# A chunked delta-rule recurrence: each two-head product on the 128x128 TensorE array becomes two products on 64x64 tiles

## The edit

`quad` issued one matmul per pair and term, with 128x128 weights (128x112 for the update) and 96 moving columns. Now it issues two, one for each head: weights 64x64, in rows and columns 0 to 63 or 64 to 127, and the 48 moving columns of the pair alone. The four waits ahead of the quads are each followed by an increment of a new semaphore `passed`, which nobody waits for, as an instruction of its own.

```diff
-                    def quad(b, *terms, rows=128):
+                    def quad(b, *terms):
                         for j in range(QP):
                             for i, (lhs, rhs) in enumerate(terms):
-                                mm = pe.matmul(banks[b][0:rows, j * D:(j + 2) * D], lhs[:, c * PAIRS + b * QP + j, 0:rows],
-                                               rhs[:, b, j:j + 2].rearrange("q p d -> q (p d)"),
-                                               start=(i == 0), stop=(i == len(terms) - 1))
+                                for h in range(2):
+                                    half = slice(h * HALF, (h + 1) * HALF)
+                                    mm = pe.matmul(banks[b][half, j * D:(j + 1) * D], lhs[half, c * PAIRS + b * QP + j, half],
+                                                   rhs[half, b, j], start=(i == 0), stop=(i == len(terms) - 1))
                         return mm
                     for b in range(QUADS):
                         pe.wait_ge(state_ready, turn + b + 1)
+                        pe.sem_inc(passed, 1)
                         quad(b, (k_turned[par], state)).then_inc(resid_done, 1)
...
                     for b in range(QUADS):
                         pe.wait_ge(resid_ready, turn + b + 1)
+                        pe.sem_inc(passed, 1)
                         quad(b, (t_turned, delta)).then_inc(write_done, 1)
...
                     for b in range(QUADS):
                         pe.wait_ge(write_ready, turn + b + 1)
+                        pe.sem_inc(passed, 1)
                         quad(b, (q_turned, state), (gates, delta)).then_inc(y_done, 1)
...
                     for b in range(QUADS):
                         pe.wait_ge(y_ready, turn + b + 1)
-                        quad(b, (k_diag[par], delta), rows=STATE).then_inc(upd_done, 1)
+                        pe.sem_inc(passed, 1)
+                        quad(b, (k_diag[par], delta)).then_inc(upd_done, 1)
```

More of the change, by code:

```diff
@@ L146, in attention @@
         w_loaded = sem("w_loaded")
-        waited = sem("waited")
+        waited, passed = sem("waited"), sem("passed")
         block = ctx.enter_context(nc.Block())
```

## What the kernel has to compute

```python
def _attn_ref(q, k, v, beta):              # B, H, S, D = 4, 8, 768, 48
    k_n = k / (norm(k) + 1e-06)
    state = zeros((B, H, D, D))
    for t in range(S):
        kt, vt, bt = k_n[:, :, t], v[:, :, t], beta[:, :, t, None]
        y[:, :, t] = einsum('bhd,bhde->bhe', q[:, :, t], state)
        v_old = einsum('bhde,bhd->bhe', state, kt)
        state = state + bt[..., None] * einsum('bhd,bhe->bhde', kt, vt - v_old)
    return y
# then _moe_ref (3072 tokens, 384 wide, 8 experts of 1024), then _moe2_ref (3072 tokens, 384 to 1024 to 384)
```

## The kernel as it stood

| | before |
|---|---|
| timed, median of 3 | 2431.81 us (2431.79 to 2432.55) |
| profiled execution, first to last instruction | 2424.5 us |
| mean granted TensorE clock | 0.988 |
| TensorE matmul (PE) busy | 2351.5 us, 97% |
| TensorE weight load (PEld) busy | 2007.9 us, 83% |
| VectorE busy | 775.5 us, 32% |
| ScalarE busy | 558.6 us, 23% |
| recurrence products | from 111 us to 482 us, in six groups |

### One profiled run, no edit

How to read it: one execution, slowest core, us unless ns; L and a number is a source line. 1 busy time by engine, 2 the same in 40 slices (tenths; PEclk the granted TensorE clock), 3 DMA queues, 4 the chain that set the end, 5 groups by cost and what they waited for, 6 DMA issues and landing times.

```text
span 2424.5 us, 34270 instructions
## 1 busy us (share of the span) xinstructions
PE 2351.5 (97%) x12342; PEld 2007.9 (83%) x12342; DVE 775.5 (32%) x1352; ACT 558.6 (23%) x1037; POOL 516.1 (21%) x407
## 2 busy tenths in 40 slices
PE   7999999889999999999999999999999999999996
PEld 5798999867888888888888888888888888788885
DVE  5877776263222222222222222222222222311111
ACT  3443333331121112112112112111111211322211
POOL 3222022221131122113113113012211301522221
PEclk9999999989999999999999999999999999999998
DMA  9555342211011001002002001000100200100000
GB/s 184 83 80 80 57 67 37 76 68 46 6 37 31 9 14 55 9 4 61 9 9 61 9 9 52 13 9 21 49 9 8 59 7 9 52 14 13 13 18 21
DMA packets 235503, 88.64 MB, mean 37 GB/s; under 512 B 180144, under 2 KB 228272, under 8 KB 235440
## 3 DMA queue, kind: packets, MB, share of 16 engines
q1 hardware_dynamic: 235440, 87.79, 16.6%
HBM read 76.66 MB, written 11.11 MB: 36 GB/s over the span
## 4 chain that ended last, share of the span: by engine, by line
PE 76%; DVE 1%; issue 1%; POOL 0%; DMA 0%; ACT 0%; DVEq 0%; ACTq 0%; POOLq 0%
PE mbank L1088 32%; PE mbank L1102 32%; PE mbank L1259 8%; PE mbank L1274 4%; DVE sums L1026 0%; DVE x_lo L1221 0%; DMA stage<-v3o 0%; POOL early L946 0%; DVE early L1010 0%; DVE h_lo L1001 0%; DVE x_hi L1224 0%; ACT h_hi L975 0%; ACT x_lo L1184 0%; DVE stage L1237 0%; DVEq L725 0%
## 5 line engine op out<-in xcount | busy, mean ns | idle before, releaser
L1001 DVE SCALAR_TENSOR_TENSOR h_lo<-mbank,h_hi 128x512 fp32r<-128x512 f32 x384 | 265.5, 692 | 963.5 <-ACT h_hi L975 963.4
L975 ACT ACTIVATE h_hi<-mbank 128x512 fp32r<-128x512 f32 x384 | 229.5, 598 | 1265.5 <-PE mbank L1088 1265.5
L1088 PE MATMUL mbank<-x_hi,w_hi 128*128 x1152 | 450.7, 391 | 12.1 <-DVE h_lo L1001 10.6
L1088 PE MATMUL mbank<-x_hi,w_lo 128*128 x1152 | 450.3, 391 | 0.0
L1088 PE MATMUL mbank<-x_lo,w_hi 128*128 x1152 | 450.2, 391 | 0.0
L1102 PE MATMUL mbank<-h_hi,w_hi 128*128 128x512 f32 x1152 | 448.6, 389 | 0.0
L1102 PE MATMUL mbank<-h_hi,w_lo 128*128 128x512 f32 x1152 | 448.4, 389 | 0.0
L1102 PE MATMUL mbank<-h_lo,w_hi 128*128 128x512 f32 x1152 | 448.3, 389 | 0.0
L946 POOL TENSOR_TENSOR early<-early 128x512 f32 (+1 forms) x144 | 182.5, 1296 | 1119.7 <-DVE early L1010 1093.7
L1088 PEld LDWEIGHTS mbank<-x_hi,w_hi 128*128 128x128 f32 x1152 | 217.3, 189 | 58.7 <-issue 13.4
L1088 PEld LDWEIGHTS mbank<-x_hi,w_lo 128*128 128x128 f32 x1152 | 217.5, 189 | 45.3
(11 more groups left out here) (158 smaller groups left out, 2291.0 us busy)
## 6 DMA issues: line engine op xcount, KB each, us to landing
stage<-in_moe_w_dram SPq DMA_DIRECT2D x128, 192.0 KB, 2.6
early<-p_rows SPq DMA_DIRECT2D x48, 256.0 KB, 3.3
k_pad<-in_k_dram SPq DMA_DIRECT2D x12, 384.0 KB, 6.5
k_raw<-in_k_dram SPq DMA_DIRECT2D x24, 192.0 KB, 5.0
q_pad<-in_q_dram SPq DMA_DIRECT2D x12, 384.0 KB, 6.8
v_raw<-in_v_dram SPq DMA_DIRECT2D x24, 192.0 KB, 4.3
x_rows<-y SPq DMA_DIRECT2D x96, 48.0 KB, 2.0
early<-x_rows SPq DMA_DIRECT2D x6, 768.0 KB, 5.7
```

The source lines that it names most:

```text
L975: act.activation(h_hi[:, f % RING], banks[f % 2][:], ACT.Relu).then_inc(high_h, 1)
L1001: dve.scalar_tensor_tensor(h_lo[:, f % RING], banks[f % 2][:], 0.0, h_hi[:, f % RING].bitcast(F32), ALU.max, ALU.subtract).then_inc(low_h, 1)
L1088: mm = pe.matmul(banks[f % 2][:], w[:, f, rows], x[:, k, tile], start=first, stop=(k == K - 1 and x is xl))
```

## On the chip

The edit saved 1.8% of the run time.

The changed kernel takes 2388.58 us (median of 4 runs, 2386.66 to 2391.16), the kernel before 2431.8 us in the same measurement. The ratio is 0.9824, with a 95% interval of 0.9811 to 0.9837: 43 us or 1.8% less. The two profiled executions span 2386.3 and 2424.5 us, 38.2 us apart.

A forecast was written before the change was run, and what follows sets the result against it. TensorE was taken to set the pace in the six groups' recurrence. Savings of 45 to 60 us, partly taken back by increments and imperfect overlap, became 44 us off: likeliest 2388 us, range 2367 to 2449.

The forecast's parts named there:

- What a product costs: TensorE products in the recurrence: cost goes by weight columns, about 0.85 ns each, so 60 ns a record at 64.
- the open point: Whether a head pair's two tiles work side by side, about 120 ns in place of 228, or in turn, 240; overlap expected.
- How much is kept: Recurrence: VectorE's fixed steps limit the gain to 6 to 9 us in each of five groups, about 15 in the last.
- The 28: TensorE's 37.1 us in a group's recurrence would fall to about 28, where VectorE paces it.
- the 45 to 60: Gain in us over all six groups' recurrences, before separate increments and imperfect overlap take some back.
- What takes some back: 192 separate increments and overlap short of two reduce the 45 to 60 us gain; 44 us is taken off the time.
- The strongest way to the other side: Tiles run one after the other in the recurrence: 16 us over twelve chunks, 2448 us; slower was given 0.30.

## Looking back

### Why the prediction was right

The kernel got 43 us faster, from 2431.8 to 2388.6 us, because the two products of a pair of heads run side by side on two 64x64 tiles. The forecast was 2388 us, with a range from 2367 to 2449.

- **What a product costs.** The prediction read a price by weight columns from three streams (114, 101 and 87 ns a record at 128, 112 and 96) and estimated 60 ns at 64. That the weight columns set it was shown: with 48 moving columns in place of 96 on the full weights, a record still took 114 ns at full clock. With neighbours on one tile, records of 64 columns began 58 ns apart at full clock, as estimated. The Trainium skill ("TensorE: Matmul & The Clock Gate", LDWEIGHTS) has the time of a weight load grow with the columns and not with the rows. These runs agree for the spacing of the records: 64 columns on 64 rows lie close to the line through the three prices on 128 rows.
- **Whether two tiles overlap.** This was the open point, decided without a row that shows it, and it is the main cause of the gain. In the changed kernel a record takes 30.5 ns, so a pair takes 122 ns in place of 228; the estimate was 120. With only the order altered, so that neighbours share a tile, records began 58 ns apart where they begin 29 apart with the tiles alternating, both at full clock, and the kernel took 2449 us. The same page (Part 3) states that products on different row groups run concurrently, and the traces agree.
- **How much is kept.** The prediction had a group's recurrence fall from 37.1 to about 28 us in five groups, where VectorE would pace it, 6 to 9 us each, and by 15 us in the last. That VectorE paces the five was right: its waits for TensorE fell by 31.6 us in them, and the recurrences by 30.4. The 28 was too low: VectorE waited 6.4 us in such a group, which leaves 31, and was busy for 29.3. The groups fell by 5.0, 4.5, 8.8, 4.3 and 7.7 us; the 8.8 and 7.7 are the two in which VectorE had waited 10.7 and 8.0. The last fell by 15.7. The sum of 46.1 us lies at the low end of the 45 to 60.
- **What takes some back.** The prediction took off 44 us and not 45 to 60, for 192 separate increments and an overlap that falls short, and priced neither. The increments cost nothing that can be seen: 64 update records with four of them in between took 1.96 us, and their starts keep one pattern across them. The overlap hardly falls short: 122 ns a pair, where 120 stood for two full tiles at work. What lies between the 45 to 60 and the 43 measured is that the recurrences gave only the low end, and a few us lost outside them (7.9 in the profiled pair), for which no cause was found. That the likeliest time was met within 1 us is in part luck.
- **What it did not name.** The granted clock, 1.00 in the whole recurrence before, falls to 0.50 for 6 us and more, twice in three of the groups and once in two, after waits of TensorE for VectorE. It looks large and costs little, since VectorE sets the length: VectorE's waits for TensorE that are left in the five groups, 6.3 us, are about the most it can cost there. With spare products, which nobody reads, put into TensorE's waits the clock stayed up, and two groups got 1.3 and 1.6 us shorter.
- **What holds the rest.** Moving VectorE's subtractions and additions three steps earlier in its inversion left the time at 2388.0 us, and filling TensorE's waits with spare products at 2390.4 and, in another dose, 2391.7. With both, two of the groups came to 27.2 us at full clock, and the kernel gained only 5 us, to 2383.7 us, within the uncertainty: other groups got longer, and ahead of the last one compose waited 5.8 us for VectorE's inverse in place of 2.3. This fits VectorE's work as what holds the five groups; a kernel with less of that work was not run.
- **The strongest way to the other side** was tiles that run one after the other, at 2448 us. The kernel with all products of one head ahead of those of the other took 2449.4 us, but this agreement is partly chance: its tiles still overlapped in part, and a clock at 0.50 for much of its recurrence made up the difference.

### What to carry to other kernels

When a block-diagonal product leaves half of its weights zero, put the blocks on tiles that share neither rows nor columns, and let neighbours in the program alternate between the tiles: with the same products in another order the gain was gone. (Whether tiles that differ in rows alone would do was not tried.) Before you price a faster engine, add up how long the next one waits for it in that stage: in five of the six groups VectorE waited 6 to 11 us for TensorE, and most of that was saved but no more, though TensorE's work nearly halved. Look at the granted clock too: with less work for TensorE it fell from 1.00 to 0.79 and 0.87 here, which matters where TensorE sets the pace.

### What the runs showed of the hardware that was not expected

- TensorE's granted clock can fall without idle time in the profile. With 48 moving columns on 128x128 weights, matmul and weight load were busy from 311.8 to 330 us without a gap; the clock was 1.00 up to 317.8 and 0.50 from 318 on. The kernel took 2597 us, 6.8% more than with 96 columns, half of which were thrown away. Two 64x64 tiles with the same 48 columns kept 1.00 through the 19.4 us of the last group.
- The overlap of the tiles reaches past a few neighbours: with all products of one head ahead of those of the other, eight records of one tile went 58 ns apart, and the next eight 29 ns apart, beside those of the other, at full clock.
